# A fused attention and mixture-of-experts kernel: the first batch's attention rearranged in its queues, banks, halves and order

## The diff under test

For batch 0 alone: the state is loaded through ScalarE's queue, ahead of the other constants, and GpSimd makes the identity right after the zeros that the state needs. SyncE issues win and w_out chunks in another order, without waits between. Stages 0 to 4 and the first G have banks of their own. VectorE copies the second half of xT. The softmax over states reads PSUM and goes in two halves, and A is split in two halves. The softmax over tokens, stage 5 and stage 7 move to steps 2 to 5 of the first tile, the turn of sread to step 6. Chunk 0 of w_out is split by ScalarE and GpSimd in place of VectorE, chunks 2 and 3 are split in steps 2 and 4, chunks 5, 7 and 6 two steps later. The matmuls that only occupy TensorE (keep_clock) stand elsewhere: 2, 1, 1 and 9 rounds in place of 6, 1 and 10.

```diff
     GR = 4
-    WARM = {0: 6, 4: 1, 5: 10}
-
-    POOL_CHUNKS = (1, 2, 3, 5, 7)
+    POOL_CHUNKS = (0, 1, 2, 3, 5, 7)
+    POOL_AT = {2: 2, 4: 3, 6: 5, 8: 7}
+    DVE_AT = {5: 4, 9: 6}
     DVE_CHUNKS = [n for n in range(WCH) if n not in POOL_CHUNKS]
...
             return S if t < B else SR
+        def stages_done(b, st):
+            return STAGES * b + (11 - st if b == 0 and st in (5, 6) else st) + 1
         block = ctx.enter_context(nc.Block())
...
             load_x(0)
-            sp.wait_ge(consts_made, 1)
-            load_state(0)
-            sp.wait_ge(consts_made, 3)
+            load_win(0)
+            load_wout(0)
+            load_win(1)
+            load_wout(1)
+            load_win(2)
+            load_win(3)
+            load_wout(2)
+            sp.wait_ge(consts_made, 6)
             sp.dma_start(wg[:, :, 0:E], w_gate.rearrange("(k p) e -> p k e", p=P)).then_inc(gate_w_loaded, 16)
-            load_win(0)
             sp.dma_start(x2_dram[TOK:TOK + 1, :], LT_buf[0:1, :]).then_inc(zero_row_stored, 16)
-            for n in range(STAGING):
-                load_wout(n)
-            for nb in range(1, NB):
-                load_win(nb)
             sp.wait_ge(stage_done, 1)
...
         def _(act):
+            def load_first_state():
+                act.wait_ge(consts_made, 1)
+                for i in range(4):
+                    src = state[0, :, :, :].rearrange("(g i) n d -> i n g d", i=4)[i]
+                    act.dma_start(stN[NS * i:NS * (i + 1), :, i, :], src).then_inc(state_loaded, 16)
             def attn_stage(b, st):
-                act.wait_ge(stage_done, STAGES * b + st + 1)
+                act.wait_ge(stage_done, stages_done(b, st))
                 if st == 0:
...
                         o = PN * (pr % 2)
-                        last = nc.scalar.copy(stT[:, pr, :], P0[:, P * pr + o:P * pr + o + PN])
+                        last = nc.scalar.copy(stT[:, pr, :], (PH[0] if b == 0 else P0)[:, P * pr + o:P * pr + o + PN])
                     last.then_inc(stT_copied, 1)
                 elif st in (1, 2):
-                    nc.scalar.copy(xT[:, 2 * (st - 1):2 * st, :], P01).then_inc(xT_copied, 1)
+                    nc.scalar.copy(xT[:, 2 * (st - 1):2 * st, :], ps[:, 2:4, :] if b == 0 else P01).then_inc(xT_copied, 1)
                 elif st == 3:
...
                     nc.scalar.copy(slot_hi(0, i), raw[i % RING]).then_inc(e0_hi_made, 1)
-            for st in range(4):
-                attn_stage(0, st)
+            load_first_state()
+            attn_stage(0, 0)
+            attn_stage(0, 1)
+            attn_stage(0, 3)
+            chunk_hi_of(0)
+            for h in range(2):
+                act.wait_ge(first_shifted, h + 1)
+                nc.scalar.activation(a[:, 512 * h:512 * (h + 1)], a[:, 512 * h:512 * (h + 1)], ACT.Exp, scale=SCALE
+                                     ).then_inc(first_exp, 1)
+            make_G_hi(0, 0)
+            act.wait_ge(stage_done, stages_done(0, 6))
+            nc.scalar.copy(A_hi[0][:, 0, :], P0).then_inc(first_A_hi, 1)
+            nc.scalar.copy(A_hi[0][:, 1, :], P1).then_inc(A_hi_made, 1)
             chunk_hi_of(1)
-            attn_stage(0, 4)
-            exp_tokens(0)
-            exp_states(0)
-            make_G_hi(0, 0)
-            chunk_hi_of(2)
-            attn_stage(0, 5)
-            attn_stage(0, 6)
-            chunk_hi_of(3)
             for c in range(FC * (B + 1)):
...
                 if t == 0:
-                    if f in (4, 6):
-                        chunk_hi_of(5 if f == 4 else 7)
-                    if f == 5:
+                    if f in POOL_AT:
+                        chunk_hi_of(POOL_AT[f])
+                    if f == 3:
+                        exp_tokens(0)
+                    elif f == 4:
+                        attn_stage(0, 5)
+                    elif f == 5:
+                        attn_stage(0, 7)
+                    elif f == 6:
                         sread_copy(0)
...
                 a3 = a.rearrange("p (q n) -> p q n", n=NS)
-                dve.wait_ge(S1_copied, b + 1)
+                dve.wait_ge(S1_copied, b)
                 nc.vector.tensor_reduce(m1[:], a3, AX.X, ALU.max).then_inc(m1_made, 1)
-                if b == 0:
-                    dve.wait_ge(m1_made, 1)
-                    nc.vector.tensor_tensor(a3, a3, m1[:].unsqueeze(2).to_broadcast([P, C * H, NS]), ALU.subtract
-                                            ).then_inc(a_shifted, 1)
-
-            def sums(b):
-                dve.wait_ge(a_exp, b + 1)
+            def sum_states(b):
+                dve.wait_ge(a_exp, b)
                 a3 = a.rearrange("p (q n) -> p q n", n=NS)
                 nc.vector.tensor_reduce(r1[:], a3, AX.X, ALU.add).then_inc(r1_step, 1)
-                dve.wait_ge(r1_step, 2 * b + 1)
+                dve.wait_ge(r1_step, 2 * b - 1)
                 nc.vector.tensor_scalar(r1[:], r1[:], 1e-9, None, ALU.add).then_inc(r1_step, 1)
-                dve.wait_ge(r1_step, 2 * b + 2)
+                dve.wait_ge(r1_step, 2 * b)
                 nc.vector.reciprocal(r1[:], r1[:]).then_inc(r1_made, 1)
-                if b == 0:
-                    dve.wait_ge(r1_made, 1)
-                    nc.vector.tensor_tensor(a3, a3, r1[:].unsqueeze(2).to_broadcast([P, C * H, NS]),
-                                            ALU.mult).then_inc(a_ready, 1)
+            def sum_tokens(b):
                 dve.wait_ge(E2_exp, b + 1)
...
                 nc.vector.reciprocal(r2[:], r2[:]).then_inc(r2_made, 1)
+            def first_softmax():
+                steps = [0]
+                def link(ins):
+                    steps[0] += 1
+                    ins.then_inc(first_step, 1)
+                    dve.wait_ge(first_step, steps[0])
+                half = [P, C * H // 2, NS]
+                def of(h):
+                    q = slice(C * H // 2 * h, C * H // 2 * (h + 1))
+                    return a[:, 512 * h:512 * (h + 1)].rearrange("p (q n) -> p q n", n=NS), m1[:, q], r1[:, q]
+                for h in range(2):
+                    a3, mx, _ = of(h)
+                    scores = ps[:, 2 + h, :].rearrange("p (q n) -> p q n", n=NS)
+                    if h == 0:
+                        dve.wait_ge(first_scores, 1)
+                    else:
+                        dve.wait_ge(stage_done, stages_done(0, 4))
+                    link(nc.vector.tensor_reduce(mx, scores, AX.X, ALU.max))
+                    nc.vector.tensor_tensor(a3, scores, mx.unsqueeze(2).to_broadcast(half), ALU.subtract
+                                            ).then_inc(first_shifted, 1)
+                for h in range(2):
+                    a3, _, sm = of(h)
+                    dve.wait_ge(first_exp, h + 1)
+                    link(nc.vector.tensor_reduce(sm, a3, AX.X, ALU.add))
+                    link(nc.vector.tensor_scalar(sm, sm, 1e-9, None, ALU.add))
+                    link(nc.vector.reciprocal(sm, sm))
+                    nc.vector.tensor_tensor(a3, a3, sm.unsqueeze(2).to_broadcast(half), ALU.mult).then_inc(first_a, 1)
             def make_A_lo(b):
+                if b == 0:
+                    dve.wait_ge(first_A_hi, 1)
+                    nc.vector.tensor_tensor(A_lo[0][:, 0, :], P0, A_hi[0][:, 0, :], ALU.subtract)
+                    dve.wait_ge(A_hi_made, 1)
+                    nc.vector.tensor_tensor(A_lo[0][:, 1, :], P1, A_hi[0][:, 1, :], ALU.subtract).then_inc(A_lo_made, 1)
+                    return
                 dve.wait_ge(A_hi_made, b + 1)
...
                 dve.wait_ge(G_hi_made, NB * b + nb + 1)
-                nc.vector.tensor_tensor(G_lo[:, :, nb * 512:(nb + 1) * 512], P01, G_hi[:, :, nb * 512:(nb + 1) * 512],
+                bank = ps[:, 4:6, :] if b + nb == 0 else P01
+                nc.vector.tensor_tensor(G_lo[:, :, nb * 512:(nb + 1) * 512], bank, G_hi[:, :, nb * 512:(nb + 1) * 512],
                                         ALU.subtract).then_inc(G_lo_made, 1)
...
                 nc.vector.tensor_tensor(uu, h, uu, ALU.subtract).then_inc(g_made, 1)
-            split_wout(0)
-            max_tokens(0)
-            max_states(0)
-            sums(0)
+            dve.wait_ge(stage_done, stages_done(0, 2))
+            nc.vector.tensor_copy(xT[:, 2:4, :], ps[:, 4:6, :]).then_inc(xT_copied, 1)
+            first_softmax()
             make_G_lo(0, 0)
...
                     make_G_lo(t, f)
-                if t == 0 and f in (5, 7):
-                    split_wout(4 if f == 5 else 6)
+                if t == 0 and f in DVE_AT:
+                    split_wout(DVE_AT[f])
+                if t == 0 and f == 2:
+                    max_tokens(0)
+                if t == 0 and f == 4:
+                    sum_tokens(0)
                 if t > 0:
...
                         v = stN[:, pr // 2, 2 * (pr % 2):2 * (pr % 2) + 2, :].rearrange("p h d -> p (h d)")
-                        last = nc.tensor.transpose(P0[:, P * pr:P * (pr + 1)], v, ident[:])
```

(120 more changed lines are left out.)

## What the kernel has to compute

```python
def attention(x, state):        # x 8 x 8 x 512 x 64, state 8 x 8 x 32 x 64
    scores = scale * x @ state.T            # softmax over the 32 states
    xread = softmax(scores) @ state
    scores2 = scale * state @ x.T           # softmax over the 512 tokens
    sread = softmax(scores2) @ x
    return concatenate([xread, sread], axis=2)
def dense(x, w_in, w_out):      # 4608 rows, 512 -> 2048 -> 512
    h = x @ w_in
    return (h - tanh(h)) @ w_out
def experts(x, w_gate, w1, w2): # 8 experts, top 1, 512 -> 1024 -> 512
    for e in range(8):
        xe = x[expert_idx == e]
        out[expert_idx == e] = gate * (relu(xe @ w1[e]) @ w2[e])
```

## The kernel as it stood

| | before |
|---|---|
| median of 3 runs | 1280.41 us |
| the profiled execution, its own time | 1278.91 us |
| its span | 1277.2 us |
| PE busy | 1213.2 us (95%) |
| DVE busy | 745.3 us (58%) |
| ACT busy | 632.8 us (50%) |
| POOL busy | 522.3 us (41%) |

### One profiled run, no edit

One profiled execution on the slowest core, in us unless ns is written; L12 is line 12 of the kernel. 1 busy time (PEld: TensorE's weight loads), 2 busy tenths in 40 slices (PEclk: granted clock), 3 DMA queues, 4 the chain that ended last, 5 costly groups with the idle time before them and its releaser, 6 DMA issues.

```text
span 1277.2 us, 20438 instructions
## 1 busy us (share of the span) xinstructions
PE 1213.2 (95%) x6740; PEld 961.1 (75%) x6741; DVE 745.3 (58%) x1018; ACT 632.8 (50%) x1088; POOL 522.3 (41%) x379
## 2 busy tenths in 40 slices
PE   6799999999999999999999965999999999999995
PEld 4577777877777777777778744888888888888884
DVE  4698788788887888878887765050500023282400
ACT  3556666666665666566654532333333333333332
POOL 3244234244243442434424232454544455555543
PEclk8899999999999999999999987999999999999998
DMA  8200301103003020020200206142411123353311
GB/s 261 67 20 1 67 3 47 23 1 67 3 9 61 1 67 3 1 67 1 77 24 4 96 18 222 42 133 82 141 66 41 41 89 123 113 168 102 104 35 37
DMA packets 74655, 80.71 MB, mean 63 GB/s; under 512 B 52063, under 2 KB 52063, under 8 KB 73570
## 3 DMA queue, kind: packets, MB, share of 16 engines
q1 hardware_dynamic: 55506, 59.80, 16.3%
q0 software_dynamic: 7568, 20.03, 4.7%
q10 hardware_dynamic: 11520, 0.09, 0.5%
HBM read 61.70 MB, written 19.49 MB: 64 GB/s over the span
## 4 chain that ended last, share of the span: by engine, by line
PE 80%; DVE 6%; POOL 5%; ACT 3%; DMA 3%; issue 2%; ACTq 0%; POOLq 0%; SPq 0%; DVEq 0%
PE ps L1002 72%; PE ps L1281 3%; POOL g_lo L480 2%; PE ps L1244 1%; DMA sread<-x_rows,take 1%; POOL xx L456 1%; POOL xx L451 1%; PE ps L1075 1%; PE ps L1019 1%; DVE u L904 1%; DVE u L897 1%; PE ps L1046 1%; ACT th L600 1%; DMA take<-expert_tokens 1%; DVE u L901 1%
## 5 line engine op out<-in xcount | busy, mean ns | idle before, releaser
L1002 PE MATMUL ps<-W,A 128*128 x1872 | 448.6, 395 | 2.8 <-ACT A L715 1.3
L1002 PEld LDWEIGHTS ps<-W,A 128*128 128x128 f32 x1872 | 347.4, 189 | 73.5 <-issue 3.8
L480 POOL TENSOR_TENSOR g_lo<-u,g_hi 128x512 fp32r<-128x512 f32 (+1 forms) x144 | 186.8, 1297 | 435.7 <-ACT g_hi L607 404.2
L1002 PE MATMUL ps<-wout,g_hi 128*128 128x512 f32 x1088 | 339.2, 393 | 0.4 <-POOL g_lo L480 0.4
L1002 PEld LDWEIGHTS ps<-wout,g_hi 128*128 128x128 f32 x1088 | 204.2, 188 | 43.8 <-POOL g_lo L480 1.1
L1002 PE MATMUL ps<-A,G 128*128 128x512 f32 x768 | 210.3, 409 | 4.4 <-issue 2.5
L1002 PE MATMUL ps<-wout,g_lo 128*128 128x512 f32 x544 | 212.4, 390 | 0.0
L889 DVE CAST W<-xn 128x1024 fp32r<-128x1024 f32 x28 | 21.5, 769 | 303.6 <-PE ps L1002 302.7
L904 DVE COPY_PREDICATED u<-big,th 128x512 f32<-128x512 uint8 (+1 forms) x144 | 179.7, 1248 | 23.4 <-DVE u L901 23.1
L1002 PEld LDWEIGHTS ps<-A,G 128*128 128x128 f32 x768 | 135.7, 189 | 67.9 <-issue 39.8
L599 ACT ACTIVATE u<-ps 128x512 f32<-128x512 f32 (+1 forms) x144 | 82.7, 574 | 118.1 <-PE ps L1002 97.9
(11 more groups left out here) (154 smaller groups left out, 1211.9 us busy)
## 6 DMA issues: line engine op xcount, KB each, us to landing
xn<-in_moe_w SPq DMA_DIRECT2D x32, 512.0 KB
xn<-in_x SPq DMA_DIRECT2D x32, 256.0 KB
x_rows<-xx SPq DMA_DIRECT2D x8, 1024.0 KB
spare<-in_moe_w SPq DMA_DIRECT2D x16, 512.0 KB
sp<-in_moe_w SPq DMA_DIRECT2D x16, 512.0 KB
win<-in_moe_w_in SPq DMA_DIRECT2D x4, 1024.0 KB, 11.2
Araw<-in_moe_w_out SPq DMA_DIRECT2D x6, 512.0 KB, 6.2
spare<-in_moe_w_out SPq DMA_DIRECT2D x2, 512.0 KB, 6.0
```

What stands on the lines that cost most here:

```text
L480: nc.gpsimd.tensor_tensor(g_lo[:, c % GR, 0:n], u[:, c % 2, 0:n], g_hi[:, c % GR, 0:n], ALU.subtract).then_inc(g_lo_made, 1)
L1002: return nc.tensor.matmul(o, l, r, start=start, stop=stop)
```

## A guess before measuring

One serial chain of 40.58 us bounds the kernel ahead of the first product, TensorE behind it. About 13.5 us off the chain, less matmuls of about 1 and waits of 2 to 3, nets about 10: 1270 us, range 1265 to 1276.

## On the chip

New time over old: 0.9884, so faster.

The kernel is faster: the median of 4 runs is 1264.8 us (1263.65 to 1267.26), against 1280.12 us for the kernel before (1278.49 to 1280.99). The ratio is 0.9884, with a 95% interval of 0.9866 to 0.9903: 15.3 us less.

What follows compares the result with a forecast made beforehand.

Steps and rivals of the forecast that it cites:

- given back: In the tile's first steps: about 1 us of token-turn matmuls and 2 to 3 us of new TensorE waits.
- the 2 of the maximum: Ahead of the first product: copy of the state scores and token maximum leave the chain, about 2 us.
- 1 of the halves: Ahead of the first product: two halves overlap ScalarE with VectorE for about 1 us more.
- the token sums: Ahead of the first product: the token sums at 29.30 leave the chain, another 2.3 us.
- G's low part: Ahead of the first product: G_lo at 31.72 now fits beside the last turns, 1.2 us off the chain.
- the token turn with its copy: Ahead of the first product: the token turn and copy, from 32.99 to 36.1, leave the chain, 3.1 us.
- The state: Start of the chain: its issue begins about 2.5 us sooner and it lands some 2 us sooner.
- strongest way to the other side: Steps 2 to 8: deferred work queues behind VectorE, TensorE waits 1.5 us each, gain gone; 0.05 within 0.2%, 0.03 slower.
- The second turn of x: Ahead of the first product: no longer waits for the first copy, its own copy goes to VectorE, about 1.5 us.
- The clock: At the first product, 2.94 us before: a shorter chain may keep the clock it lacked; no size of its own.

## Review

### Why the prediction was right, and where its sum was off

The forecast of 1270 us in 1265 to 1276, faster, had the direction and the place right: ahead of the first product one chain is what everything waits for, and TensorE bounds all that follows. The measured median of 1264.8 us (runs from 1263.65 to 1267.26) stands at the very edge of the range, 0.2 us below its lower end: the gain was 15.3 us where 10 were forecast. Both terms of the sum erred on the same side, 15.16 us off the chain for 13.5, and 0.3 given back for 3 to 4.

**The main cause.** The serial chain ahead of the first product is shorter: the first product of the whole kernel starts at 25.42 us in place of 40.58, 15.16 us sooner, and the time fell by 15.3. Three quarters of it come behind the scores. Put back one after the other, parts of that stretch account for 10.3 of its 11.24 us. From ScalarE's copy of the scores to the first product: 11.04 us with the change; 12.53 with the token softmax and its turn ahead of the first product again; 17.50 with the first G also in the banks of the turns; 21.32 with GpSimd's splits of w_out also beside the softmax; 22.28 before. The costs are those of this order; in another they differ, as the next paragraph but one shows. What is left, 0.96 us, was not taken apart; all these kernels read the scores from PSUM and go in halves, and with the halves alone undone the stretch took 12.31 us. Ahead of the stretch, with the state put back behind x on SyncE's queue, the chain was 2.0 us longer and the kernel took 1267.1 us; another 0.95 us of the state's 2.96 was not isolated.

**The sum by rows.** Read row by row, the prediction's terms for this stretch came out. From the copy of the scores to the end of the softmax over states 10.99 us became 8.15, 2.8 less, for the 2 of the maximum and 1 of the halves; the token sums (2.4), G's low part (1.3) and the token turn with its copy (3.1) left the chain, for 2.3, 1.2 and 3.1. What the sum left out is the last piece, from A's turn to the first product: 4.46 us (36.12 to 40.58) became 2.85 (22.57 to 25.42). Before, its eight turns took 1.94 us at a granted clock of 0.50; now four of them go ahead, the other four took 0.66 us at 1.00, and A is copied and split in halves. The state came 3.0 us sooner at its first matmul, for 2.

**What the rows did not say.** The prediction put about 7.4 us on the maximum, the sums, the turn and its copy leaving the chain, as if this work cost what its rows show. That is what leaves if it is the only change: with that part alone the stretch went from 22.28 to 15.42 us, though the kernel only from 1279.9 to 1277.3. But with banks of its own for G, and GpSimd silent, the same work costs 1.5 us of chain, and the kernel took 1265.6 us with it. The largest items in the rows were waits. One is a TensorE that stood 5.3 us idle ahead of the token turn, since the bank of G was not free. The other is two VectorE steps over two columns, each beside a split of w_out on GpSimd in the kernel before:

```profile
20.35 2.34 POOL L438 TENSOR_TENSOR wout<-Araw,wout 128x1024 fp32r<-128x1024 f32 x1 [13.96 <-ACT wout L592]
20.60 2.12 DVE L781 TENSOR_SCALAR m<-m 128x2 f32<-128x2 f32 x1
...
28.11 3.39 POOL L438 TENSOR_TENSOR wout<-spare,wout 128x1024 fp32r<-128x1024 f32 x1 [5.42 <-ACT wout L592]
29.22 2.30 DVE L805 TENSOR_SCALAR r<-r 128x2 f32<-128x2 f32 x1
```

Each ends when the split does, and with nothing on GpSimd they take 0.17 and 0.16 us. The prediction suspected this of the first one, in its strongest way to the other side, but booked both to moving the token work.

**G in banks of its own.** The prediction gave it no price; it put 1.2 us on G's low part, which was to fit beside the last turns. With G back in the shared banks, token turn, its copy and A's turn stood one after the other behind that low part: TensorE stood idle for 3.02 us, then took 1.94 and 1.97 us for turns that take 1.04 and 1.09, and the stretch was 4.97 us longer (1271.2 us against 1265.6). So in this order it is the banks, more than the move of the token work, that take the serial piece between the softmax and A's turn off the chain, and 1.8 us of their worth is the clock behind the wait.

**The second turn of x.** It was put at 1.5 us, for a wait and a copy that went away. From the state's first matmul to the scores' own only 0.1 us went away (6.78 to 6.70 us): the filler matmuls between (0.85 us), and 3.43 us for 16 turns that run one after the other, took the place of the wait, and VectorE's copy takes 1.24 us where ScalarE's took 1.02. What was gained there, another 0.9 us, came from the score matmuls themselves: 2.04 us before, at a granted clock of 0.50, and 1.17 after at 1.00.

**What is given back.** This is the term that was most wrong: 3 to 4 us forecast, 1 of matmuls and 2 to 3 of waits, because VectorE had only 2 us in 20 free. Measured: 83.32 us became 83.63 for the first 16 steps, 0.3. TensorE did take up the turn (8 matmuls, 1.09 us), but was busy only 0.2 us more (78.15 and 78.34): the other matmuls took 0.9 us less, half of it in the first product. Its waits add up to much the same, 5.2 us before and 5.3 after, from other places. A transfer held up the kernel before:

```profile
75.71 1.04 ACT L592 CAST wout<-Araw 128x1024 fp32r<-128x1024 f32 x1 [4.24 <-DMA Araw<-in_moe_w_out]
...
76.84 2.41 POOL L438 TENSOR_TENSOR wout<-Araw,wout 128x1024 fp32r<-128x1024 f32 x1 [3.52 <-ACT wout L592]
```

ScalarE stood 4.24 us idle at chunk 7, and from there to 89 us TensorE waited three times for VectorE, 1.74 us. After the change chunk 7 has its place two steps later, the chunk has landed, and the trace has no such wait:

```profile
67.13 1.07 ACT L612 CAST wout<-Araw 128x1024 fp32r<-128x1024 f32 x1
```

That the places matter was shown on the kernel before with the token work deferred: with the old places its first 16 steps took 89.00 us, with chunks 5, 7 and 6 two steps later 85.29, and the kernel took 1277.3 and 1272.7 us. The prediction had the splits as load on the engines, and no term for a chunk that had not landed. That the later places are also what keeps the waits away in the changed kernel is argued from this: it was not run with the old places.

**The strongest way to the other side.** TensorE was to wait in every one of steps 2 to 8. It did not: from 50 to 70 us it was busy for 20.00 of 20 us, with VectorE at 18.51, and the token turn waited 0.4 us. A VectorE that is nearly full was no wait here; why it kept ahead was not tested.

**The clock.** The prediction allowed that a shorter chain may keep the clock that the first product lacked; its items add up to 13.1, which leaves 0.4 us for that. The first product's six matmuls took 2.94 us before and 2.48 after, 0.5 us less, though behind the start of the first product and not ahead of it. The granted clock in them was 0.50 before and 0.60 after, between its two levels of 1.2 and 2.4 GHz on the mean: TensorE had stood 2.2 us idle just ahead. The Trainium skill, in "TensorE: Matmul & The Clock Gate", section "What's actually happening", has the lower clock as the state after idling and the full one as the state after activity. The traces here agree: 0.50 behind an idle stretch of 3.02 us, and 1.00 from 34 to 50 us with the change, where TensorE was busy for 12.8 of 16 us.

### What to carry to other kernels

Before an operation is moved off a chain because its row is long, compare the row with the same operation elsewhere: here two columns in 2.1 us was a neighbour on GpSimd, and keeping that neighbour silent was worth 3.8 us of chain (with G in the shared banks), where moving the work was worth 1.5 (with G in banks of its own). Give each short serial stage a bank of its own where banks are free: here the shared one made two turns wait 3.0 us for its last reader, and TensorE came back from that wait at half its clock. And when a gain ahead of a loop is not kept, look for something that the loop needs and that has not landed: of the 8.0 us that the deferral alone gained ahead of the first product 2.3 were left 16 steps later, and moving three chunks of w_out by two steps gave 3.7 back.

### What was not expected of the hardware

A VectorE multiply of 128x2 elements took 0.17 us alone, and 2.15 us when a GpSimd subtraction of 128x1024 had begun 0.25 us ahead of it; it ended with that. A VectorE product of 128x512 by a broadcast took 0.69 us alone and 2.53 us beside another, while a reciprocal of 128x16 at the start of the same subtraction took its usual 0.25 us. The Trainium skill, in "SBUF — State Buffer", section "SBUF: two separate sides", says that VectorE and GpSimd share one pair of SBUF ports, and that whichever starts first, a GpSimd operation or a VectorE operation of certain kinds (one in a mode that uses two ports, or, against a GpSimd operation that reads SBUF, one with two inputs there), holds it for the whole instruction while the other waits. The traces agree, with 2.15 us of 2.37 for the multiply, and the product has two inputs in SBUF.

A wait was paid twice on TensorE: with G in the shared banks the idle stretch before the token turn was 3.02 us, and 1.8 us more went to the same turns at the lower clock. Whether filler matmuls in that stretch would have kept the clock was not tried.
